# Block 0 of a fused three-layer kernel, worked in two halves of 256 tokens

**Trace summary.** The page is one execution under the profiler, slowest core; times in us unless marked ns, Lnnn a source line. Parts: engine busy times, 40 slices in busy tenths (PEclk is TensorE's granted clock), DMA queues, the critical chain, the costliest instruction groups (busy, mean ns, idle before and its releaser), DMA issues.

```text
span 1397.9 us, 20754 instructions
## 1 busy us (share of the span) xinstructions
PE 1366.4 (98%) x7134; PEld 1230.5 (88%) x7134; DVE 1167.2 (83%) x1563; ACT 1083.6 (78%) x1487; POOL 393.2 (28%) x294
## 2 busy tenths in 40 slices
PE   7878999999999999999999999999999999999999
PEld 6867898898989989989899998989998999998988
DVE  8999979889888888889788888988889888888622
ACT  5987878887787977878897787888778797787521
POOL 3544152413233240423314133240423324000000
PEclk8999999999999999999999999999999999999999
DMA  8400000000100000000000100000000000000000
GB/s 215 110 0 33 1 32 13 32 12 1 43 1 31 11 31 11 0 31 11 31 11 0 43 0 31 11 31 11 0 31 11 31 11 1 12 1 0 12 12 12
DMA packets 13186, 32.40 MB, mean 23 GB/s; under 512 B 1630, under 2 KB 7644, under 8 KB 13144
## 3 DMA queue, kind: packets, MB, share of 16 engines
q1 hardware_dynamic: 12408, 31.65, 7.4%
q10 hardware_dynamic: 736, 0.20, 0.1%
HBM read 25.55 MB, written 6.29 MB: 23 GB/s over the span
## 4 chain that ended last, share of the span: by engine, by line
PE 91%; DVE 6%; ACT 1%; DMA 1%; issue 1%; SPq 0%; POOL 0%; POOLq 0%; ACTq 0%
PE dn L930 40%; PE bank L919 10%; PE bank L920 10%; PE bank L921 10%; PE bank L924 10%; PE bank L925 10%; PE bank L940 1%; DVE num L834 1%; DVE num L847 1%; DVE num L831 1%; DVE num L853 1%; DVE den L832 1%; DVE den L842 1%; DMA num<-in_moe_w_in_dram 1%; PE bank L943 0%
## 5 line engine op out<-in xcount | busy, mean ns | idle before, releaser
L930 PE MATMUL dn<-dn_w,num 128*128 128x192 f32 x2048 | 376.9, 329 | 7.8 <-DVE num L853 7.8
L930 PEld LDWEIGHTS dn<-dn_w,num 128*128 128x128 f32 x2048 | 342.8, 192 | 14.0 <-DVE num L853 8.7
L677 ACT ACTIVATE den<-bank,coef 128x512 f32<-128x512 f32 x256 | 175.7, 686 | 164.5 <-PE bank L925 155.7
L930 PE MATMUL dn<-dn_w,glu 128*128 128x192 f32 x1536 | 279.6, 326 | 0.0
L930 PEld LDWEIGHTS dn<-dn_w,glu 128*128 128x128 f32 x1536 | 255.1, 190 | 4.2
L831 DVE TENSOR_TENSOR num<-num,bank 128x512 f32<-128x512 f32 x256 | 175.0, 683 | 86.4 <-ACT num L679 85.0
L847 DVE SCALAR_TENSOR_TENSOR num<-num,coef,seed 128x1024 f32<-128x1024 f32 x128 | 165.6, 1294 | 49.5 <-ACT seed L700 49.1
L679 ACT ACTIVATE num<-bank,coef 128x512 f32<-128x512 f32 x256 | 199.8, 780 | 0.0
L882 DVE TENSOR_TENSOR glu<-glu,bank 128x512 f32<-128x512 f32 x192 | 131.1, 683 | 75.4 <-PE bank L925 73.7
L617 POOL TENSOR_TENSOR conv<-conv,prod 128x768 f32<-128x768 f32 x70 | 128.3, 1833 | 220.0 <-DVE den L842 101.3
L834 DVE SCALAR_TENSOR_TENSOR num<-num,coef,bank 128x512 f32<-128x512 f32 x256 | 190.1, 743 | 0.0
(11 more groups left out here) (152 smaller groups left out, 2010.7 us busy)
## 6 DMA issues: line engine op xcount, KB each, us to landing
x_in<-in_x_dram SPq DMA_DIRECT2D x14, 960.0 KB
out_dram<-y_out SPq DMA_DIRECT2D x15, 384.0 KB, 2.3
w_blk<-in_weight_gen_dram SPq DMA_DIRECT2D x14, 112.0 KB, 2.0
dn_w<-in_moe_w_out_dram SPq DMA_DIRECT2D x1, 1536.0 KB, 18.4
dn_w<-in_moe_w_out_dram SPq DMA_DIRECT2D x1, 1152.0 KB, 19.6
num<-in_moe_w_in_dram SPq DMA_DIRECT2D x2, 384.0 KB
num<-in_moe_w_in_dram SPq DMA_DIRECT2D x4, 192.0 KB
x_in<-in_x_dram SPq DMA_DIRECT2D x1, 768.0 KB
```

The costliest lines, as they stand in the source:

```text
L677: act.activation(chunk(den, c % 8), h, ACT.Abs, scale=B_RAW[:, 1:2])
L930: done = pe.matmul(banks[:, j // 2, j % 2 * D:(j % 2 + 1) * D], acts[:, j * P:(j + 1) * P], w, start=first and j % 2 == 0, stop=last, skip ...
```

**Timings so far.**

| what | value |
|---|---|
| time, median of 3 | 1401.26 us (1400.17 to 1401.29) |
| profiled execution, span | 1397.9 us |
| granted TensorE clock, mean | 0.990 |
| TensorE busy | 1366.4 us (98%) |
| VectorE busy | 1167.2 us (83%) |
| ScalarE busy | 1083.6 us (78%) |
| GpSimd busy | 393.2 us (28%) |
| VectorE step of 1024 columns, L842, mean over the span | 1232 ns |

**Task.**

```python
# 8192 tokens (2 x 4096) of width D = 192
w = softmax(weight_gen, over the 7 taps)                 # [B, S, 8 heads, 7 taps]
attn[s, head] = sum_k w[s, head, k] * x[s - 6 + k, head] # causal, 24 columns a head
h = attn @ w_in                                          # 192 -> 2048
P = a0 + a1 h + a2 h^2 + a3 h^3
Q = 1 + |b0| |h| + |b1| h^2
y = (P / (Q + 1e-6)) @ w_out                             # 2048 -> 192
yn = y / sqrt(mean(y^2) + 1e-6) * rms_g
out = (silu(yn @ w_gate) * (yn @ w_val)) @ w2_out        # 192 -> 1536 -> 192
```

**Modification.** Block 0 is worked in two halves of 256 tokens. A bank then holds two chunks of the first layer for 256 tokens each instead of one for 512, so that the steps of ScalarE and VectorE keep their width. VectorE makes the tap products of the first half, GpSimd those of the second. The norm, gate, value and down2 of block 0 run once for each half. The first weight pieces are narrower (256, 256, 512 and 1024 columns instead of 512, 768 and 768), the second half of block 0's tokens is loaded behind the last of them, and the first w_out matrix is loaded ahead of the second group. All four opening lists are new, the banks in them are given entry by entry, and GpSimd's list has no waits behind VectorE's steps, of which the old one has 27. Six more products on constants stand ahead of the first product. The lists of the loop are the same, reformatted.

```diff
+HALF = T // 2
+H_ROW = 2 * 192
+FILL = 6
 PE_OPENING = opening("""
-up1 0 0, up1 1 0, up1 2 0, up1 3 0, up1 4 0 < up1 0 0, up1 5 0 < up1 1 0, up1 6 0 < up1 4 0, tap 0 1,
...
-xpose 0 2 < up1 12 1, down1 6 1, down1 7 1, xpose 1 2 < up1 13 1, gate 0 0 < up1 14 1, value 0 0 < xpose 0 2,
...
+up1 0 0 0, up1 1 0 1, up1 2 0 2, up1 3 0 3, half 0 0, half 1 0, up1 4 0 0 < up1 0 0, up1 5 0 1 < up1 1 0,
+up1 6 0 2 < up1 2 0, half 2 0, half 3 0, half 4 0, half 5 0, half 6 0, up1 7 0 3 < up1 3 0, down1 0 0,
...
+up1 15 0 3 < up1 11 0, tap 0 1, tap 1 1, tap 2 1, tap 3 1, xnx 0 0 0 < up1 12 0, tap 4 1, tap 5 1,
+gate 0 0 1 < up1 13 0, tap 6 1, down1 8 0, down1 9 0, value 0 0 2 < up1 14 0, gate 1 0 3 < up1 15 0, down1 10 0,
+up1 0 1 0 < xnx 0 0, down1 11 0, gate 2 0 1 < gate 0 0, up1 1 1 2 < value 0 0, up1 2 1 3 < gate 1 0,
...
+up1 8 1 3 < value 1 0, down2 0 0, down2 1 0, gate 4 0 1 < value 2 0, up1 9 1 2 < gate 3 0, gate 5 0 1 < gate 4 0,
...
 POOL_OPENING = opening("""
-norm 0 1, mul 0 1, low 0 0, mul 1 1, mul 2 1, mul 3 1, mul 4 1, mul 5 1 < py 1 0, mul 6 1 < qy 1 0,
-low 1 0 < qy 1 0, low 2 0 < py 2 0, low 3 0 < py 2 0, less 0 2, low 4 0 < py 4 0, low 5 0 < py 4 0,
...
+half 0 0, half 1 0, half 2 0, less 0 1, low 0 0, low 1 0, half 3 0, half 4 0, norm 0 1, half 5 0, half 6 0, low 2 0,
+low 3 0, low 4 0, mul 0 1, low 5 0, low 6 0, low 7 0, low 8 0, low 9 0, mul 1 1, rms 0 0, mul 2 1, mul 3 1, mul 4 1,
...
-        EARLY, LATE = 4 * P, 10 * P
+        CUTS = (0, 2 * P, 4 * P, 8 * P, F1)
...
             load_logits(0)
-            load_own(HALO)
+            sp.dma_start(x_in[:, HALO * D:(HALO + 2) * D], x_rows[:, 0:2 * D]).then_inc(x_in_ready, 16)
             load_before(HALO, (HALO // 2, HALO), halo_near)
             load_before(HALO, (0, HALO // 2), halo_far)
+            for n in range(UP1_PIECES - 2):
+                load_piece(n)
             load_logits(1)
-            sp.wait_ge(halo_near, 32)
-            for n in range(UP1_PIECES):
+            for n in range(UP1_PIECES - 2, UP1_PIECES):
+                load_piece(n)
+            sp.dma_start(x_in[:, (HALO + 2) * D:XW], x_rows[:, 2 * D:SLOTS * D]).then_inc(own_b, 16)
+            load_piece(UP1_PIECES)
+            src, dst = DOWN[0]
+            sp.dma_start(dst[:, :, :], src).then_inc(down_in[0], 16)
+            for n in range(UP1_PIECES + 1, len(PIECES) - 1):
                 load_piece(n)
...
+            def second_half_product(_, n):
+
+                if n == 0:
+                    pool.wait_ge(tap0, K)
+                    pool.wait_ge(own_b, 16)
+                while_reading_psum("half", n, 0)
+                half_product(pool, FIRST_B[n], 1, K - 1 - n).then_inc(tap0_b, 1)
...
+            def half_first_layer(name, n, m, ah, al, bh, bl, m_ah, m_al, m_b, half):
+
+                t = half_tokens(half)
+                for e in range(2):
+                    f = slice((m + e) * P, (m + e + 1) * P)
+                    o = bank_of(name, 0, n)[:, e * HALF:(e + 1) * HALF]
+                    pe.matmul(o, ah[:, f], m_ah[:, t], start=e == 0, stop=False, skip_group_check=True)
+                    pe.matmul(o, ah[:, f], m_al[:, t], start=False, stop=False, skip_group_check=True)
+                    pe.matmul(o, al[:, f], m_ah[:, t], start=False, stop=False, skip_group_check=True)
+                    pe.matmul(o, bh[:, f], m_b[:, t], start=False, stop=False, skip_group_check=True)
+                    done = pe.matmul(o, bl[:, f], m_b[:, t], start=False, stop=True, skip_group_check=True)
+                return done
...
-            for n in range(3):
+            for n in range(5):
                 pe.wait_ge(tap0, n + 1)
-                flip_and_add(0, FIRST[n], n == 0, False)
-            for k in (3, 5):
-                pe.wait_ge(sum0, (k - 1) // 2)
-                flip_and_add(0, FIRST[k], False, k == 5)
+                half_flip(0, FIRST_A[n], n == 0, False)
+            pe.wait_ge(sum0, 1)
+            half_flip(0, FIRST_A[5], False, True)
+            for n in range(FILL):
+                pe.matmul(dn2[:, 0, 0:P], seed[:, 0:P], seed[:, 0:P], start=True, stop=True)
             pe.wait_ge(wlo0, 2)
```

More of the change, by code:

```diff
@@ L24, with waits_behind @@
 WARM = 13
+FILL = 6
 def program(text):
-    steps = [entry.split() for line in text.strip().splitlines() for entry in line.split(",") if entry.strip()]
+    steps = [entry.split()[:3] for line in text.strip().splitlines() for entry in line.split(",") if entry.strip()]
     return [(name, int(n), int(lag)) for name, n, lag in steps]
+def waits_behind(text):
+    steps = [entry.split() for line in text.strip().splitlines() for entry in line.split(",") if "<" in entry]
+    return {(name, int(n)): (step, int(number), int(lag) - int(of)) for name, n, lag, _, step, number, of in steps}
 def opening(text):
@@ L38, in opening @@
             step, _, behind = entry.partition("<")
-            name, n, blk = step.split()
-            steps.append((name, int(n), int(blk), behind.split()))
-    return [(name, n, blk, (w[0], int(w[1]), int(w[2])) if w else None) for name, n, blk, w in steps]
+            name, n, blk, *at = step.split()
+            steps.append((name, int(n), int(blk), behind.split(), int(at[0]) if at else None))
+    return [(name, n, blk, (w[0], int(w[1]), int(w[2])) if w else None, at) for name, n, blk, w, at in steps]
 PE_PROGRAM = program("""
[L45 to L54, removed]
+value 1 3, up1 0 1, gate 4 3, down1 8 2, down2 0 3, down1 9 2, up1 1 1, up1 2 1, value 2 3, up1 3 1, down1 10 2,
+down2 1 3, down1 11 2, down2 2 3, value 3 3, gate 5 3, up1 4 1, value 4 3, up1 5 1, down1 12 2, down2 3 3,
+down1 13 2, value 5 3, up1 6 1, gate 6 3, up1 7 1, down2 4 3, down1 14 2, down2 5 3, down1 15 2, value 6 3,
+gate 7 3, value 7 3, gate 8 3, up1 8 1, up1 9 1, gate 9 3, up1 10 1, down2 6 3, down1 0 1, down2 7 3, gate 10 3,
+value 8 3, value 9 3, gate 11 3, value 10 3, value 11 3, up1 11 1, down2 8 3, down1 1 1, xnx 0 2, down2 9 3,
+down1 2 1, xnx 1 2, down1 3 1, up1 12 1, up1 13 1, up1 14 1, up1 15 1, down1 4 1, down2 10 3, xpose 0 0,
+down1 5 1, down2 11 3, down1 6 1, xpose 1 0, down1 7 1, gate 0 2, gate 1 2, value 0 2, gate 2 2, gate 3 2,
 """)
@@ L93 @@
[L93 to L102, removed]
@@ new lines @@
+""")
+POOL_TEXT = """
+add 6 1, less 0 0, norm 0 0, mul 0 0, mul 1 0, mul 2 0 < qy 6 2, add 1 0, mul 3 0, add 2 0 < py 7 2, mul 4 0,
+add 3 0 < qy 0 1, mul 5 0, rms 0 2, add 4 0 < newton 1 1, mul 6 0, add 5 0,
+"""
+POOL_PROGRAM = program(POOL_TEXT)
+BEHIND_IN_LOOP = waits_behind(POOL_TEXT)
+PE_OPENING = opening("""
+up1 0 0 0, up1 1 0 1, up1 2 0 2, up1 3 0 3, half 0 0, half 1 0, up1 4 0 0 < up1 0 0, up1 5 0 1 < up1 1 0,
+up1 6 0 2 < up1 2 0, half 2 0, half 3 0, half 4 0, half 5 0, half 6 0, up1 7 0 3 < up1 3 0, down1 0 0,
@@ new lines @@
+gate 6 0 1 < xnx 1 0, down1 4 1, value 5 0 0 < value 4 0, up1 14 1 1 < gate 6 0, xpose 0 2 3 < up1 12 1, down2 3 0,
+down2 4 0, up1 15 1 0 < value 5 0, gate 7 0 2 < up1 13 1, down1 5 1, down1 6 1, xpose 1 2 3 < xpose 0 2, down2 5 0,
+down1 7 1, down1 8 1, gate 8 0 1 < up1 14 1, up1 0 2 2 < gate 7 0, up1 1 2 3 < xpose 1 2, gate 9 0 1 < gate 8 0,
+up1 2 2 0 < up1 15 1, value 6 0 1 < gate 9 0, down1 9 1, down1 10 1, value 7 0 2 < up1 0 2, up1 3 2 3 < up1 1 2,
+up1 4 2 1 < value 6 0, up1 5 2 2 < value 7 0, value 8 0 0 < up1 2 2, down1 11 1, up1 6 2 3 < up1 3 2,
@@ new lines @@
+value 9 0 1 < up1 4 2, down1 12 1, up1 7 2 0 < value 8 0, down1 13 1, down1 14 1, gate 10 0 1 < value 9 0, down2 6 0,
+down2 7 0, down1 15 1, down2 8 0, down2 9 0, gate 11 0 2 < up1 5 2, value 10 0 1 < gate 10 0, up1 8 2 3 < up1 6 2,
+value 11 0 2 < gate 11 0, up1 9 2 1 < value 10 0, up1 10 2 0 < up1 7 2, down1 0 2, down2 10 0, up1 11 2 3 < up1 8 2,
+down1 1 2, xnx 0 1 2 < value 11 0, down2 11 0, down1 2 2, down1 3 2, xnx 1 1 1 < up1 9 2, up1 12 2 0 < up1 10 2,
+up1 13 2 3 < up1 11 2, up1 14 2 2 < xnx 0 1, down1 4 2, down1 5 2, xpose 0 3 1 < xnx 1 1, up1 15 2 0 < up1 12 2,
@@ L150 @@
+mul 5 1, mul 6 1, less 0 2, norm 0 2, mul 0 2, mul 1 2, mul 2 2, add 1 2, add 2 2, mul 3 2, add 3 2, rms 1 0, mul 4 2,
+add 4 2, mul 5 2, mul 6 2, add 5 2, less 0 3, add 6 2, norm 0 3, mul 0 3, mul 1 3, add 1 3, mul 2 3, mul 3 3, add 2 3,
+add 3 3, rms 0 1, mul 4 3, mul 5 3, add 4 3, mul 6 3, add 5 3,
 """)
@@ L155 @@
 AT_FIRST = {
-    ("value", 1): ("gate", 1, 1),
-    ("up1", 0): ("value", 0, 1),
-    ("gate", 4): ("gate", 2, 1),
-    ("up1", 1): ("gate", 3, 1),
+    ("value", 1): ("gate", 1, 1), ("up1", 0): ("gate", 2, 1),
+    ("gate", 4): ("gate", 3, 1), ("up1", 1): ("value", 0, 1),
 }
@@ L203, in iteration @@
                 ops[name](i - lag, n)
-    for name, n, blk, _ in first:
+    for name, n, blk, _, _ in first:
         ops[name](blk, n)
@@ L287, in build @@
         small_in = sem("small_in")
+        gain_in = sem("gain_in")
         wgen_first = [sem(f"wgen_first{n}") for n in range(2)]
         wgen_in = sem("wgen_in")
-        piece_in = [sem(f"piece_in{n}") for n in range(10)]
```

(160 more changed lines are left out.)

291 lines of the change are left out of this document (168 added, 123 removed).

**After the run.** The edit hardly moved the run time (+0.19%).

| | time, us | against before |
|---|---|---|
| before | 1401.15, median of 10 (1400.17 to 1402.54) | |
| changed | 1404.48, median of 10 (1400.75 to 1405.21) | 1.0019, 95% interval 1.001 to 1.0028 |

The change made the kernel 0.19% slower: 3.3 us by the medians.

What follows compares the result with a forecast made beforehand. The prediction took the feeding of TensorE in the opening as the bound, with VectorE causing its waits. Gains of 5, 10 and 2 us, less costs of 3 and 5, made 9 us faster: 1392 us, range 1384 to 1400.

Steps and rivals of the forecast that it cites:

- First step of the sum: Opening: VectorE makes half of block 0's convolution, first product awaits fewer weights and starts at 12 to 13 us: minus 5.
- Second step: Block 0's gate and value work, in halves, starts near 55 us and fills TensorE's waits: minus 8 to 13, clock 2 or 3 more.
- Third step: Block 0's 400 products of 256 columns cost TensorE 6 us more than 200 wide ones, partly inside waits: plus 3.
- Fourth step: Opening: GpSimd takes half the convolution without waits on VectorE, whose steps beside it take longer: plus 4 to 6 us.
- strongest case against itself: VectorE stays the limit, GpSimd stretches 30 of its steps, plus 15; narrow products add 6: 1410 us; chance of slower 0.11.

**Why the prediction was wrong.**

The forecast was 9 us faster, 1392 us; the kernel became 3.3 us slower, 1404.48. The sum counted an earlier start, gate and value work in TensorE's waits, narrower products and GpSimd's work beside VectorE. It had no term for when the data behind the first weight pieces arrive.

**Main cause.** The change also rearranged the first 25 us of transfers, and that was not in the sum at all. The second half of block 0's tokens is issued behind all of w_in, just ahead of a weight piece of 768 KB and the 1536 KB of w_out, and lands 13.6 us after its issue, at 25.1 us; the last w_in piece lands at 24.4 us. TensorE stands 7.3 us for the tap products made of the one and 4.2 us for the low part of the other, and VectorE has 7.1 us less to do between 20 and 40 us than in the kernel before (11.86 us against 18.99). With these rows loaded ahead of the weights and the later transfers held back the kernel took 1394.64 us, with nothing left out: 8 to 10 us of the missing 12.

**First step of the sum: an earlier start, minus 5 us. The start came, the gain did not.** The first product starts at 13.29 us instead of 17.73. The step failed in taking that for a gain at the end, on the premise that useful work won early always shortens it. TensorE works off four pairs of chunks by 18.9 us and then stops, as the next work needs data that the new order brings last. An earlier start is worth something only if what is needed behind it comes earlier too.

**Second step: gate and value work fills the waits, minus 8 to 13 us, and 2 more for the clock. The right size, at a later time.** TensorE's idle time between 80 and 140 us fell from 11.8 to 0.8 us and the clock there rose from 0.89 to 1.00. But the work started at 88.6 us, not at 55: the late transfers and the stretched steps stand ahead of it. Nor had it started at 126.96 before, as the prediction read its row: that product belongs to the first layer, and the first gate product of the kernel before starts at 133.93. The clock in the 60 us before fell from 0.90 to 0.77, which gave back what it gained. With the transfers mended gate work starts at 77.6 us, so they explain 11 of the 34 us by which it was late.

**Third step: the narrow products, plus 3 us. About right, in part by luck.** The prediction took 0.13 us a product, 6 us in all, and struck off half as hidden in waits. In the kernel before, with the last block alone in narrow products, where TensorE never waits, they cost 2.0 to 2.7 us; in the trace they follow each other in 0.12 us. So the price was over twice too high, and halving it came near. The same term left out the flipping of block 0's tap products, which rose from 30 to 39 tiles, and six filling products. TensorE has 230 instructions more in all and 4.9 us more busy time, in a kernel that it bounds. How these 4.9 us are shared between more instructions and a lower clock is not shown: in the run with both costs taken out (below) the same 7364 instructions took 1367.3 us, 0.9 more than before, at a mean granted clock of 0.95 instead of 0.90 over the first 140 us.

**Fourth step: GpSimd beside VectorE, plus 4 to 6 us. About the right size, as far as is shown.** With GpSimd's subtractions for the gate and value weights cut to 32 columns, and so these low parts left out, the kernel took 1397.34 us, 6 to 7 us less. With the transfers mended as well it took 1389.44, 15 us less than the changed kernel, so the two costs add within the noise. But the kernel before makes the same low parts, and part of this cost is in it too. VectorE's steps of 1024 columns between 15 and 80 us take 1.41 us each there (18 steps) and 1.87 in the changed kernel (14); over the usual 1.23 that is 3 us in all against 9, so VectorE lost about 6 us more than before. This is an estimate from two traces; no run took the low parts out of the kernel before. The prediction's strongest case against itself put this cost at 15 us, beside 6 for the narrow products; neither was that large.

**The sum with what was measured.** With the transfers mended and nothing left out the change brings 1394.64 us, about 6 us below the kernel before: less than the 9 forecast, and inside the forecast range. With GpSimd's subtractions cut short too it is 1389.4 us, 12 us below. The late transfers cost 8 to 10 of these and the subtractions 6 to 7, and the kernel ends 3 us behind. The 12 us are not the worth of the change alone, since the kernel before was not relieved of its own subtractions.

**What stays open.** The prediction took it that TensorE, once it has a backlog, never stops. Between 140 and 240 us it now has 3.0 us of idle time, and 2.8 to 3.0 in every version in halves, where the kernel before has none. That is as much as the whole loss of 3.3 us. VectorE is 98.9% busy there, against 90.2%, which suggests that it sets the pace; this was not tried apart. Nor is it settled whether VectorE should make some of the low parts: 1393.78 us against 1394.64, with intervals that overlap.

**What to carry to other kernels.**

When a change splits the first block to start sooner, write down for each engine what it needs next and when that lands; a start 4.4 us earlier was lost to one transfer 13.6 us long. A rearranged opening can trade idle time one for one: compare the idle time of the limiting engine stretch by stretch, since the total (28.6 and 28.7 us here) shows neither the gain nor the loss. Work given to GpSimd is not free while VectorE combines two operands that both lie in SBUF: place it beside PSUM reads, and check that it fits there whole.

**What the runs showed of the hardware.**

A VectorE step of 1024 columns with both tensors in SBUF took 1.22 us alone and 2.83 to 2.87 beside a GpSimd subtraction of 768 columns (1.8 us alone), while VectorE's steps that read one operand from PSUM kept their 0.68 and 0.74 us beside the same GpSimd work. The Trainium skill, page "SBUF — State Buffer", section "Who interferes with whom", says that a VectorE instruction with two SBUF inputs contends with a GpSimd instruction that reads SBUF, over a shared pair of ports that is locked exclusively. The trace agrees. If each side held the ports for a whole instruction, 1.22 and 1.8 us in turn would make 3.0 (an estimate from these two durations), near the 2.83 to 2.87 measured.

A transfer was slowed by transfers issued after it from the same queue. Block 0's second half, issued at 11.4 us, was there at 25.1 us with the gate and w_out transfers issued 0.6 and 1.3 us behind it, and at 21.1 us with those held back.

At full clock products of 256 columns followed each other in 0.12 us and those of 512 in 0.23. The weight loads of the narrow ones, 0.19 us each in the trace, began every 0.12 us as well and left no gap: 400 narrow products cost 2.0 to 2.7 us more than 200 wide ones.
